# Inverse of the softmax sums turned on TensorE and stored in rows of 512 bytes; pairs of heads completed one head later; the first head split on GpSimd

### What is the reference?

```python
# q, k, v: (2, 8, 768, 64), proj: (64, 6)
q_bits = (einsum('bhsd,dk->bhsk', q, proj) > 0); k_bits = (einsum('bhsd,dk->bhsk', k, proj) > 0)
mask   = bucket(q_bits)[:, :, :, None] == bucket(k_bits)[:, :, None, :]
scores = where(mask, q @ k^T / sqrt(64), -1e9)
attn   = exp(scores - max(scores))
attn   = attn / (sum(attn) + 1e-9)
x      = (attn @ v) as (2, 768, 512)
# spatial: h = relu(x @ w_in); u, v = halves; gated = u * (w_spatial @ layernorm(v) + b); x = gated @ w_out
# channel: out = x + relu(layernorm(x) * g_ln @ w_ch1) @ w_ch2
```

### What was edited?

The 128x6 inverse is transposed on TensorE into PSUM (beside the hash's columns), copied by ScalarE to the 6x128 tile `turned`, and stored from there. VectorE takes the inverse two tiles sooner. In SyncE's order the load of `Rden` comes after the loads of the next head. GpSimd completes a pair one head later, and makes the denominators ahead of that. In the first head the low parts of Q and K and the high part of K move from VectorE and ScalarE to GpSimd, and `planes` is filled by two loads in place of four.

```diff
             def rden_to_rows(hh):
-                sp.wait_ge(rden_done, hh + 1)
-                sp.dma_start(rden_rows[hh, :].rearrange("(t p) -> p t", t=T), rden[:, :],
-                             allow_slow_non_contiguous=True).then_inc(rden_out, 16)
+                sp.wait_ge(rden_copied, hh + 2)
+                sp.dma_start(rden_rows[hh, :].rearrange("(t p) -> t p", t=T), turned[:, :]).then_inc(rden_out, 16)
...
                 if h > 0:
                     move(h - 1, 0)
-                if h > 1:
-                    rden_to_all(h - 2)
...
                 if h + 3 < HEADS:
                     load_qk(h + 3)
+                if h > 1:
+                    rden_to_all(h - 2)
                 if h > 0:
                     move(h - 1, 1)
...
+            def turn(hh):
+                pe.wait_ge(rden_done, hh + 1)
+                pe.wait_ge(rden_copied, hh + 1)
+                nc.tensor.transpose(bank[0:T, HASH_BANK, TURNED], rden[:, :], ident).then_inc(rden_turned, 1)
...
                     transposes(g0 + n, n)
+                    if n % T == T - 1 and n > T:
+                        pe.wait_ge(bits_made, hh0 + n // T + 3 if hashed else HEADS)
+                        turn(hh0 + n // T - 1)
...
+                    if b == 0 and t == 2:
+                        turn(HEADS - 1)
...
+            def copy_turned(hh):
+                act.wait_ge(rden_turned, hh + 2)
+                passed(act)
+                act.wait_ge(rden_out, 16 * (hh + 1))
+                nc.scalar.activation(turned[:, :], bank[0:T, HASH_BANK, TURNED], ACT.Copy).then_inc(rden_copied, 1)
...
+                    if b == 0 and t == HC:
+                        copy_turned(HEADS - 1)
...
             def inverse(hh):
                 dve.wait_ge(den_done, hh + 1)
                 passed(dve)
-                dve.wait_ge(rden_out, 16 * (hh + 1))
+                dve.wait_ge(rden_turned, hh + 1)
                 nc.vector.reciprocal(rden[:, :], den[:, :]).then_inc(rden_done, 1)
...
-                    if n % T == T - 1 and n > T:
+                    if n % T == HC and n > T:
                         inverse(hh0 + n // T - 1)
...
             for hh in range(HEADS):
                 s = hh % 2
-                split_qk(hh, s, first=hh == 0)
+                split_qk(hh, s)
+                if hh >= 2:
+                    denominators(hh - 2)
                 if hh == 1:
                     for n in range(2):
                         load_piece(n)
-                elif hh % 2 == 0 and 2 <= hh < 2 + 2 * KD:
-                    split_piece(hh // 2 - 1)
-                elif hh >= 5 and hh % 2:
-                    complete((hh - 5) // 2)
-                if hh >= 2:
-                    denominators(hh - 2)
+                elif hh % 2 and hh < 3 + 2 * KD:
+                    split_piece((hh - 3) // 2)
+                elif hh % 2 == 0 and hh >= 6:
+                    complete((hh - 6) // 2)
                 split_v(hh, s)
+            complete(NP - 3)
             denominators(HEADS - 2)
+            complete(NP - 2)
             denominators(HEADS - 1)
-            for p in range(NP - 2, NP):
-                complete(p)
+            complete(NP - 1)
...
-            act.wait_ge(k_in[0], 16)
-            rounded(KH[0][:, :], k_raw[0][:, :], first_k_hi)
...
             first_bits(Q2[0], 0, least, weight, 0)
-            dve.wait_ge(head_split, 1)
-            nc.vector.tensor_tensor(Qs[0][D:P, :], q_raw[0][D:P, :], f32(Qs[0][D:P, :]), ALU.subtract).then_inc(first_split, 1)
             dve.wait_ge(signs_k_made, 3)
             first_bits(KL[0], 2, least_k, weight_k, 1)
-            dve.wait_ge(first_k_hi, 1)
-            nc.vector.tensor_tensor(KL[0][0:D, :], k_raw[0][0:D, :], f32(KH[0][0:D, :]), ALU.subtract).then_inc(first_split, 1)
```

More of the change, by code:

```diff
@@ L169, in bucket_attention_mlp_kernel @@
         den_part, den, rden = (put(n, [P, T], F32) for n in ("den_part", "den", "rden"))
+        turned = put("turned", [T, P], F32)
         end_b = cursor[0]
@@ L244, in bucket_attention_mlp_kernel @@
         PT_BANKS = (4, 5)
-        HASH_BANK = 7
+        HASH_BANK, TURNED = 7, slice(C, C + P)
         FIRST_BITS = 2 * QUAD
@@ L281, in bucket_attention_mlp_kernel @@
         first_split = sem("first_split")
-        first_k_hi = sem("first_k_hi")
         piece_split = sem("piece_split")
@@ L289, in bucket_attention_mlp_kernel @@
         sums_copied = sem("sums_copied")
+        rden_turned, rden_copied = sem("rden_turned"), sem("rden_copied")
         bits_out = [sem(f"bits_out{s}") for s in range(2)]
@@ L387, in _ @@
             sp.sem_inc(scores_ready, SCORES_START)
-            for start in (hash_mm, bits_made):
+            for start in (hash_mm, bits_made, rden_turned, rden_copied):
                 sp.sem_inc(start, 1)
@@ L504, in _ @@
             sp.wait_ge(head_split, 4)
+            sp.wait_ge(q2_in[0], 16)
+            sp.wait_ge(first_hash, 2)
             load_head(2, 0)
@@ L535, in lo_of, with split_qk @@
                 nc.gpsimd.tensor_tensor(dst, src, f32(hi), ALU.subtract).then_inc(done, 1)
-            def split_qk(hh, s, first=False):
+            def split_qk(hh, s):
                 pool.wait_ge(q_in[s], 16 * (hh // 2 + 1))
@@ L544, in split_qk @@
                 hi_of(Qs[s][:, :], q_raw[s][:, :], head_split)
[L545 to L555, removed]
+                pool.wait_ge(k_in[s], 16 * (hh // 2 + 1))
+                hi_of(KH[s][:, :], k_raw[s][:, :], head_split)
+                pool.wait_ge(head_split, n + 2)
+                lo_of(Qs[s][D:P, :], q_raw[s][D:P, :], Qs[s][D:P, :], head_split)
+                pool.wait_ge(head_split, n + 3)
+                lo_of(KL[s][0:D, :], k_raw[s][0:D, :], KH[s][0:D, :], head_split)
                 pool.wait_ge(head_split, n + 4)
@@ L786, in steps @@
                     transposes(g0 + n, n)
+                    if n % T == T - 1 and n > T:
+                        pe.wait_ge(bits_made, hh0 + n // T + 3 if hashed else HEADS)
+                        turn(hh0 + n // T - 1)
                     if hashed and n % T == 1:
                         pe.wait_ge(bits_made, hh0 + n // T + 2)
+                        if n > T:
+                            pe.wait_ge(rden_copied, hh0 + n // T)
                         pe.wait_ge(qk_in, 32 * (hh0 + n // T + 2))
@@ L1009, in _ @@
             warm(8)
-            pe.wait_ge(planes_signed, 1)
+            pe.wait_ge(planes_signed, 2)
             pe.wait_ge(q_in[0], 16)
@@ L1072, in steps @@
                                 pt(n, j).rearrange("p (k q) -> p k q", k=HC), pt_hi)
+                    if n % T == T - 1 and n > T:
+                        copy_turned(hh0 + n // T - 1)
+            def copy_turned(hh):
[3 more added lines that the diff above has]
+                nc.scalar.activation(turned[:, :], bank[0:T, HASH_BANK, TURNED], ACT.Copy).then_inc(rden_copied, 1)
             def xt(b, t):
@@ L1188, in _ @@
             act.wait_ge(planes_clear, 1)
-            for a in range(4):
-                rows = slice(a // 2 * D, (a // 2 + 1) * D)
-                act.dma_start(planes[rows, a * NB:(a + 1) * NB], proj).then_inc(planes_in, 16)
+            for side in range(2):
+                act.dma_start(planes[side * D:(side + 1) * D, 3 * side * NB:(3 * side + 1) * NB], proj).then_inc(planes_in, 16)
             act.wait_ge(warm_ready, 1)
@@ L1195, in _ @@
             rounded(Q2[0][0:D, :], q_raw[0][0:D, :], first_split)
-            act.wait_ge(k_in[0], 16)
-            rounded(KH[0][:, :], k_raw[0][:, :], first_k_hi)
-            act.sem_inc(first_split, 1)
             act.wait_ge(first_split, 1)
@@ L1505, in _ @@
                     nc.vector.memset(f32(operand[D:P, :]), 0.0).then_inc(rows_clear, 1)
-            dve.wait_ge(planes_in, 64)
-            nc.vector.tensor_scalar(planes[:, NB:3 * NB], planes[:, NB:3 * NB], -1.0, 1.0, ALU.mult,
-                                    ALU.mult).then_inc(planes_signed, 1)
+            dve.wait_ge(planes_in, 32)
+            for side, plus in enumerate((0, 3 * NB)):
+                rows, minus = slice(side * D, (side + 1) * D), (1 + side) * NB
+                nc.vector.tensor_scalar(planes[rows, minus:minus + NB], planes[rows, plus:plus + NB], -1.0, 1.0,
+                                        ALU.mult, ALU.mult).then_inc(planes_signed, 1)
             dve.wait_ge(signs_made, 2 + 3 * G)
```

### Where does the old version spend its time?

How to read it: one execution, slowest core, us unless ns; L and a number is a source line. 1 busy time by engine, 2 the same in 40 slices (tenths; PEclk the granted TensorE clock), 3 DMA queues, 4 the chain that set the end, 5 groups by cost and what they waited for, 6 DMA issues and landing times.

```text
span 740.8 us, 11692 instructions
## 1 busy us (share of the span) xinstructions
PE 662.4 (89%) x3548; PEld 590.4 (80%) x3548; DVE 466.2 (63%) x878; ACT 320.1 (43%) x675; POOL 361.7 (49%) x340
## 2 busy tenths in 40 slices
PE   6998778777878799793999999799999989999997
PEld 2897568677767698693988999689899868999886
DVE  5998476566657696182546648855556698555544
ACT  2886466555656586141124424252332432233310
POOL 2867467563735360169100103465666775556630
PEclk9999899988988899896999999999999999999999
DMA  4867676656666632143100001111112105111102
GB/s 147 258 129 155 126 147 127 147 124 126 123 132 122 114 71 54 33 155 105 58 1 0 1 1 58 57 58 58 57 58 104 67 15 185 58 57 57 58 0 86
DMA packets 42206, 64.60 MB, mean 87 GB/s; under 512 B 17112, under 2 KB 26744, under 8 KB 42168
## 3 DMA queue, kind: packets, MB, share of 16 engines
q1 hardware_dynamic: 40504, 58.62, 31.9%
q0 software_dynamic: 1344, 5.51, 2.5%
q10 hardware_dynamic: 320, 0.01, 0.0%
HBM read 48.63 MB, written 4.67 MB: 72 GB/s over the span
## 4 chain that ended last, share of the span: by engine, by line
PE 54%; DMA 24%; POOL 5%; SPq 5%; issue 5%; DVE 4%; ACT 1%; DVEq 0%; POOLq 0%; ACTq 0%
PE bank L711 16%; PE bank L713 16%; PE bank L712 16%; DMA rden_rows<-rden 11%; DMA bit_rows<-bits 7%; DMA lesser<-OT 3%; DMA qk_raw<-kkT 3%; PE bank L756 2%; POOL WspL L535 1%; SPq L394 1%; PE bank L770 1%; PE bank L730 1%; PE bank L731 1%; POOL Qs L535 1%; PE bank L772 1%
## 5 line engine op out<-in xcount | busy, mean ns | idle before, releaser
L1265 DVE TENSOR_SCALAR_CACHE_REDUCE negated<-bank 128x768 bf16<-128x768 f32 x96 | 91.8, 956 | 47.5 <-PE bank L731 43.8
L1041 ACT ACTIVATE PTh<-bank 128x384 fp32r<-128x384 f32 x192 | 85.8, 492 | 74.7 <-PE bank L756 70.1
L1280 DVE SCALAR_TENSOR_TENSOR PTl<-bank,PTh 128x384 fp32r<-128x384 f32 x192 | 98.5, 551 | 10.0 <-ACT PTh L1041 8.0
L1046 ACT ACTIVATE Pe<-bank,neg_max 128x768 f32<-128x768 f32 x96 | 87.0, 906 | 14.1 <-DVE negated L1265 13.9
L756 PE MATMUL bank<-cst,Pe 128*128 128x128 f32 x576 | 88.1, 290 | 3.0 <-DVE PTl L1280 2.9
L711 PE MATMUL bank<-BH,W1H 128*128 128x384 f32 x224 | 77.0, 344 | 7.6 <-DVE U4s L1416 3.4
L756 PEld LDWEIGHTS bank<-cst,Pe 128*128 128x128 f32 x576 | 71.1, 148 | 14.5 <-DVE PTl L1280 4.6
L770 PE MATMUL bank<-PTh,Vs 128*128 128x384 f32 x186 | 76.2, 410 | 2.2 <-ACT OT L1054 2.2
L711 PE MATMUL bank<-W2H,Hh 128*128 128x512 f32 x192 | 75.9, 395 | 1.6 <-DVE Hl L1422 1.0
L713 PE MATMUL bank<-BH,W1L 128*128 128x384 f32 x224 | 76.4, 341 | 0.0
L712 PE MATMUL bank<-BL,W1H 128*128 128x384 f32 x224 | 76.4, 341 | 0.0
(11 more groups left out here) (156 smaller groups left out, 1518.2 us busy)
## 6 DMA issues: line engine op xcount, KB each, us to landing
w_pair<-w_ch SPq DMA_DIRECT2D x16, 1024.0 KB, 4.9
q_raw<-qqT SPq DMA_DIRECT2D x16, 384.0 KB, 5.2
k_raw<-kkT SPq DMA_DIRECT2D x16, 384.0 KB, 5.9
v_raw<-v SPq DMA_DIRECT2D x16, 192.0 KB
Xun<-OT SPq DMA_DIRECT2D x32, 96.0 KB, 5.6
Rden<-rden_rows SPq DMA_DIRECT2D x16, 192.0 KB, 4.7
out<-Y SPq DMA_DIRECT2D x12, 256.0 KB, 2.0
qk_raw<-qqT SPq DMA_DIRECT2D x15, 192.0 KB, 6.0
```

The source lines that it names most:

```text
L1041: nc.scalar.activation(dst, src, ACT.Copy).then_inc(done, 1)
L1046: nc.scalar.activation(Pe[n % 2][:, :].rearrange("p (c n) -> p c n", c=2), bank[:, 2 * (n % 2):2 * (n % 2) + 2, 0:C], ACT.Exp, bias=neg_ma ...
L1265: nc.vector.tensor_scalar(halves(negated[:, :]), bank[:, 2 * (n % 2):2 * (n % 2) + 2, 0:C], -SCALE, NO_MATCH, ALU.mult, ALU.min, accum_out ...
L1280: nc.vector.scalar_tensor_tensor(out=PTl[m][part], in0=pt(n, j).rearrange("p (k q) -> p k q", k=HC), scalar=EVERY_KEY, in1=f32(PTh[m][part ...
```

### How fast was the old version?

| | before |
|---|---|
| median of 3 runs | 740.04 us (739.8 to 740.63) |
| the profiled execution, its own time | 742.94 us |
| its span in the profile | 740.8 us |
| granted TensorE clock, mean | 0.945 |
| PE busy | 662.4 us, 89% |
| DVE busy | 466.2 us, 63% |
| POOL busy | 361.7 us, 49% |
| ACT busy | 320.1 us, 43% |
| queue q1 (SyncE's): packets, MB, share of 16 engines | 40504, 58.62, 31.9% |

### Did it help?

Run time went down by 10.1%.

The kernel after takes 664.77 us (median of 4 runs, 664.25 to 665.91) against 739.92 us: a ratio of 0.8994, 95% interval 0.8965 to 0.9023. The profiled execution of after took 664.53 us and spans 662.7 us, against 742.94 and 740.8 us before. The two spans differ by 3 us more than the medians do (78.1 against 75.2), as the profiled execution of before was its slowest.

A forecast was written before the change was run, and what follows sets the result against it. The prediction took the order of SyncE's queue, not an engine, to bind the attention. Its sum was 740 - 66 + 4 + 6 - 2 - 7 = 675 us, range 660 to 706 us.

The forecast's parts named there:

- The pace of a head: Attention: a head takes 13.4 us at the engines' pace, so the attention lasts 216 us, 66 us less.
- the two heads before the stores bite: Early attention before: hash matmuls one head apart at 34.09 and 47.48 us, giving 13.4 us a head.
- less 4 for the transposes: Attention: 4 us taken back for 16 transposes and copies on engines that are then the limit.
- 6 for waits that stay: Attention: 6 us taken back for waits remaining on GpSimd (completion and splits nearly fill a head's time) and SyncE.
- 2 2/3 heads: End of the attention: part of the about 14 2/3 heads, 196 us, that the forecast counted from 34.09 us.
- What the store costs by: SyncE's queue in the attention: its order binds, as loads of q, k and hash input stand behind the store's wait.
- the wait of 101.1 us: SyncE's queue: the load behind the inverse's store waited 13 times, 101.1 us in all, while TensorE idles for later loads.
- The start: Before the first scores: VectorE has two subtractions fewer, 2 us less.
- The end: Behind the attention: the last inverse's store takes some 3 us, its transpose and copy stand behind other tiles; 7 us less.
- The way to slower: Attention: the turn ties TensorE and ScalarE to GpSimd's denominators; if late, some 5 us more a head, about 755 us.

### Why was the prediction right on the time, and where its steps were off?

The forecast was 675 us with 660 to 706 us; 664.8 us were measured. The main cause of the gain: the inverse of the sums was stored as 768 elements of 4 bytes for each head, which took some 10 us to land and delayed the transfers around it, and now goes out as 6 rows of 512 bytes in 1.17 us. A head then takes 13.5 us in place of 18.9. With the store turned, and the inverse taken two tiles sooner for it, the kernel before took 673.1 us; with only the element store put back into the changed kernel it took 705.0 us, 40 us more. Each of the stretches below came out somewhat better than forecast, and none made up for another.

**The pace of a head, right.** The forecast took 13.4 us from the two heads before the stores bite, and let the attention fall by 66 us, less 4 for the transposes and 6 for waits that stay: 56 us. It fell by 61.2 us. From 29.88 to 192.57 us the changed kernel has twelve heads of 13.56 us, 0.17 us a head or 2 us in all above the 13.39 us before. Behind them stand 39.1 us, where the forecast had 2 2/3 heads, some 35.7 us. So transposes, waits and the last heads took 5.4 us, where 10 us had been set aside. That is the term that was mis-sized most. Copying and turning are hidden: TensorE's idle time in the attention is 2.6 us in all.

**What the store costs by, only half right.** The forecast named the order of SyncE's queue as the limit and the wait of 101.1 us behind the store as the cost. With the store kept and that wait taken away (the row loaded from elsewhere) the kernel still took 719.1 us, only 22 us less, and the queue waited 105.4 us for the next transfer, for which it had waited 39.0 us before. Issued on ScalarE's queue, an extra element store still cost 44 us over the changed kernel, in which VectorE's waits for it were 12.7 us. So the wait was mostly a symptom: transfers issued while the elements were under way landed late (the bits' store in 5.7 us before, 12.5 us with the wait gone, 1.9 us with the short store). How the elements do it stays open: where they had a queue to themselves, their own packets were booked with 2.6% of the DMA engines' time, while that of the other queue's packets rose from 55.4 to 84.3%. That only the load's place was at fault is refuted: the move alone gave 722.9 us, and undoing it in the changed kernel 666.8 us, no difference. The forecast's number held in spite of this, because it was taken from the pace of heads without the store, and not from the wait.

**The clock, contained but not named.** The heads that gave the 13.4 us ran at the full 2.4 GHz (granted clock 1.00 from 16 to 60 us), while the attention as a whole had 0.91 of it. TensorE's idle time and its lower clock went together. An idle stretch of before, and the work behind it (columns as in the stretches above: the stretch, its length, busy time of PE, PEld, DVE, ACT and POOL, the granted clock, DMA share, GB/s):

```profile
110.00:113.00 3.00, 0.00 (x0) 0.00 (x0) 0.52 (x2) 0.73 (x2) 2.87 (x3) 1.00 0.03 4
115.30:117.00 1.70, 1.70 (x8) 1.70 (x7) 1.62 (x4) 1.51 (x3) 1.44 (x1) 0.50 0.90 233
```

TensorE does nothing for 3 us and then works at the lower of its two levels, 1.2 GHz. Of the attention's 61 us, 41.6 us are idle time and 19.5 us are busy time.

**The start, 4.2 us and not 2.** Two subtractions fewer on VectorE were to bring it. With the first head split as before the changed kernel took 667.3 us, which can't be told from 664.8. The start is now paced otherwise: VectorE's sign change of `planes`, the input of the hash matmuls, starts at 4.79 us and not at 7.63, behind two loads in place of four, and the hash of the first head follows. That this brought the 4.2 us was read from the two traces; no run took it apart.

**The end, 10.1 us and not 7.** The store there took 1.17 us, not 3, and stood 9 us behind the attention's last matmul, as foreseen. With the last inverse turned sooner and two pieces of weights split ahead of the last completion the kernel took 657.3 us, so GpSimd's chain was still the limit of that stretch: TensorE's wait of 7.9 us for the last piece was gone, and 7.5 us with it.

**The rest, 2.7 us, not foreseen.** The MLPs ran at a granted clock of 1.00, not 0.98. No run shows why.

**The way to slower, as told, didn't occur, but GpSimd's order did matter.** TensorE and ScalarE hanging on late denominators was the fear. With GpSimd's old order the changed kernel took 673.1 us, 8 us more; VectorE waited 0.7 us for denominators. The time went into VectorE's copy of the sums (128x6), which took up to 1.85 us in place of 0.16 when it began during a two-input instruction of GpSimd, and ended with it. With the copy moved to ScalarE the same order took 665.6 us. The Trainium skill (SBUF — State Buffer, Who interferes with whom) states this: VectorE in a two-port mode and GpSimd share one pair of ports, whoever issues first keeps it for the whole instruction, and the other "fully blocks". The trace agrees, with the two ends 0.04 us apart; no row shows in which mode the copy ran.

### What carries over to other kernels?

Look for stores whose runs are single elements, however few their bytes: 3 KB in 4-byte elements delayed the transfers around them, from SyncE's queue and from ScalarE's alike, while a transpose on TensorE and a copy of 0.25 us turned them into rows that land in 1.17 us. When a queue waits long for one transfer, ask how the transfers around it land before blaming the order: a wait taken away alone came back, for the most part, one step on. And a low busy share of the DMA engines clears nobody: from 60 to 220 us it was 0.65 with the wait, and 0.93 with the wait gone and the same elements. And place small VectorE copies away from long two-input instructions of GpSimd, or give them to ScalarE.

### What did the runs show of the hardware?

- A store of 768 elements of 4 bytes took 9.1 to 11.7 us to land. A 96 KB store beside it landed in 11.9 to 12.5 us, not in 1.9. With the elements on ScalarE's queue it landed in 10.0 us, hardly sooner, which I had not expected.
- The elements' own packets were booked with 2.6% of the 16 DMA engines' time from 60 to 220 us, and those of the other queue with 84.3% where it is 55.4% without the elements. In the kernel before the engines moved 5 GB/s in the last 6.8 us of one such store.
- A VectorE instruction of 0.16 us took up to 1.85 us beside a GpSimd instruction of 1.83 us.
- The shares of DMA busy time didn't show the trouble between the two kernels: 0.62 in the attention before and 0.60 after, at 130 and 168 GB/s. Where loads and elements were under way together they did: from 60 to 220 us the share was 0.93 with the wait gone and 0.98 with the element store put back into the changed kernel, against 0.65 before and 0.59 after.
